# Attention values as whole fp32 products for two experts in the two column halves of the array

## The diff under test

The values v stay whole in fp32 (in the memory of `x1`), and so do the turned probabilities. Chunks of turned probabilities are brought out once: the even ones by ScalarE, the odd ones by VectorE. Values are formed per pair, in four parts spread over four tiles: expert 0 of the pair into the upper 64 output rows (column half 0 of the array), expert 1 into the lower 64 (column half 1), as fp32 products. The turned weights go into the other half of the pair's own PSUM bank. "half" and "join" are gone; VectorE multiplies the values by the weights straight from PSUM, twice (fp32r high, and fp32), and GpSimd keeps the subtraction that makes the low part. Values lag four tiles behind the scores instead of two.

```diff
-    OR = 3
+    OR = 4
+    PT_FROM = [0] + [PT_LAST[4 * q + 3] for q in range(PAIRS)]
+    PTH = PTN // 2
...
-        if n % 2 == 0 and n >= 4:
-            MIXTURE.append(("half", n // 2 - 2))
-        last = [("values", n - 2)] if n >= 2 else []
+        if n % 4 == 0 and n >= 8:
+            MIXTURE.append(("mult", n // 4 - 2))
+        last = [("values", n - 4)] if n >= 4 else []
...
-        if n % 2 == 0 and n >= 4:
-            MIXTURE.append(("join", n // 2 - 2))
         if n % 4 == 3:
             if n >= 7:
-                MIXTURE.append(("share", n // 2 - 2))
+                MIXTURE.append(("share", n // 4 - 1))
...
-        order = [("up", 0), ("half", UNITS - 2), ("join", UNITS - 2), ("values", TILES - 2), ("up", 1), ("values", TILES - 1),
-                 ("half", UNITS - 1), ("join", UNITS - 1), ("up", 2), ("share", UNITS - 1)]
+        order = [("up", 0), ("mult", PAIRS - 2)] + [("values", m) for m in range(TILES - 4, TILES)]
+        order += [("up", 1), ("share", PAIRS - 1), ("up", 2), ("mult", PAIRS - 1)]
...
-        probs_t = x_all[:, :].rearrange("p (u a j c) -> p u a j c", u=2, a=2, j=NC)
+        with nc.sbuf_tensor("probs_t", [P, 4, NC, MT], fp32) as probs_t:
+            pass
+        x_all = sb("x_all", [P, 4 * NC * MT], fp32r)
...
-        vh = sb("vh", [P, NC, EP, 4, HD], fp32r)
+        x1 = sb("x1", [P, NC, DM])
+        v_s = x1[:, :, 0:E * HD]
...
-        def outputs(u):
-            return bank((B_AV, B_ON)[u % 2], MT)
+        def outputs(q):
+            return psum[:, (B_AV, B_ON)[q % 2], 0:MT], psum[:, (B_AV, B_ON)[q % 2], MT:2 * MT]
...  (GpSimd)
-                    g.tensor_tensor(ont[:, q % OR, HI, :], osum[:, q % 2, :], share[:, :], ALU.mult)
-                    g.tensor_tensor(osum[:, q % 2, :], osum[:, q % 2, :], share[:, :], ALU.mult)
                     g.tensor_tensor(ont[:, q % OR, LO, :], osum[:, q % 2, :], ont[:, q % OR, HI, :].bitcast(fp32),
                                     ALU.subtract).then_inc(s["ont_lo"], 1)
...  (ScalarE)
-                        ins = copy(v_high[:, x, :, :, :], ...)
+                        ins = copy(v_s[:, x, :], bank(B_PROJ[n % 4], E * HD))
-                elif step == "turn":
+                elif step == "turn" and n % 2 == 0:
-                    copy(probs_t[:, u % 2, HI, j0:j0 + nj, (n % 2) * P:(n % 2 + 1) * P],
-                         quad(B_PT[x % 2])[:, 0:nj, :]).then_inc(s["pt_hi"], 1)
-                elif step == "half":
-                    copy(osum[to, q % 2, :], outputs(u)[fr, :]).then_inc(s["half_done"], 1)
+                    copy(probs_t[:, u % 4, j0:j0 + nj, (n % 2) * P:(n % 2 + 1) * P],
+                         quad(B_PT[0])[:, 0:nj, :]).then_inc(s["pt_act"], 1)
...  (VectorE)
-                        low(v_low[:, x, :, :, :], v_high[:, x, :, :, :], ...)
-                elif step == "turn":
+                elif step == "turn" and n % 2 == 1:
-                    low(probs_t[:, u % 2, LO, j0:j0 + nj, at], probs_t[:, u % 2, HI, j0:j0 + nj, at],
-                        quad(B_PT[x % 2])[:, 0:nj, :]).then_inc(s["pt_lo"], 1)
+                    vec.tensor_copy(probs_t[:, u % 4, j0:j0 + nj, (n % 2) * P:(n % 2 + 1) * P],
+                                    quad(B_PT[1])[:, 0:nj, :]).then_inc(s["pt_dve"], 1)
-                elif step == "join":
-                    vec.tensor_tensor(osum[rows, u // 2 % 2, :], outputs(u)[rows, :], osum[rows, u // 2 % 2, :],
-                                      ALU.add).then_inc(s["sum_done"], 1)
+                elif step == "mult":
+                    dve.wait_ge(s["share_out"], b * PAIRS + q + 1)
+                    vec.tensor_tensor(ont[:, q % OR, HI, :], outputs(q)[0], share[:, :], ALU.mult).then_inc(s["ont_hi"], 1)
+                    vec.tensor_tensor(osum[:, q % 2, :], outputs(q)[0], share[:, :], ALU.mult).then_inc(s["ont_mul"], 1)
...  (TensorE)
                     if x >= 2:
-                        pe.wait_ge(s["pt_lo"], b * PTN + x - 1)
+                        pe.wait_ge(s[("pt_act", "pt_dve")[x % 2]], b * PTH + x // 2)
...
-                    for j in range(mid) if half == 0 else range(mid, last_j + 1):
+                    for j in range((last_j + 1) * part // 4, (last_j + 1) * (part + 1) // 4):
                         lo_col = P if j == last_j else 0
-                        for a in (HI, LO):
-                            ins = mm(outputs(u)[:, lo_col:MT], vh[:, j, e // 2, 2 * (e % 2):2 * (e % 2) + 2, :].rearrange("p a d -> p (a d)"),
-                                     probs_t[:, u % 2, a, j, lo_col:2 * P],
-                                     start=j == 0 and a == HI, stop=j == last_j and a == LO)
+                        for a in range(2):
+                            rows = slice(HD * a, HD * a + HD)
+                            ins = mm(outputs(q)[0][rows, lo_col:MT], v_s[:, j, (e + a) * HD:(e + a + 1) * HD],
+                                     probs_t[:, (2 * q + a) % 4, j, lo_col:MT], start=j == 0, stop=j == last_j)
...
                 elif step == "share":
-                    pe.wait_ge(s["scl_done"], b * PAIRS + q + 1)
-                    pe.wait_ge(s["sum_done"], b * UNITS + n + 1)
+                    pe.wait_ge(s["scl_done"], b * PAIRS + n + 1)
```

More of the change, by code:

```diff
@@ L94, in build_program @@
     PT_LAST = [max(x for x in range(PTN) if PTC[x][0] == n) + 1 for n in range(TILES)]
+    PT_FROM = [0] + [PT_LAST[4 * q + 3] for q in range(PAIRS)]
+    PTH = PTN // 2
+    assert all(x % 2 == 0 for x in PT_FROM)
     MLPT = NU * FT
@@ L233, in build_program @@
         wo_s = sb("wo_s", [P, 2, EP, DM], fp32r)
-        x_all = sb("x_all", [P, 2 * 2 * NC * MT], fp32r)
+        with nc.sbuf_tensor("probs_t", [P, 4, NC, MT], fp32) as probs_t:
+            pass
+        x_all = sb("x_all", [P, 4 * NC * MT], fp32r)
         xt = x_all[:, 0:2 * KD * T].rearrange("p (a k t) -> p a k t", a=2, k=KD)
-        probs_t = x_all[:, :].rearrange("p (u a j c) -> p u a j c", u=2, a=2, j=NC)
         with nc.sbuf_tensor("raw", [P, 8 * T], fp32) as raw:
@@ L254, in hid @@
             return qk_rows[:, 2 * KD:2 * KD + 2, (m % HR) * MT:(m % HR + 1) * MT]
-        with nc.sbuf_tensor("x1_wide", [P, NC, E * 2 * HD], fp32) as x1_wide:
-            x1 = x1_wide[:, :, 0:DM]
-        vh = sb("vh", [P, NC, EP, 4, HD], fp32r)
-        v_high, v_low = vh[:, :, :, 0:4:3, :], vh[:, :, :, 1:3, :]
+        x1 = sb("x1", [P, NC, DM])
+        v_s = x1[:, :, 0:E * HD]
         with nc.sbuf_tensor("fs", [P, 7 * 512], fp32) as fs:
@@ L268, in build_program @@
         qs_fs = fs[:, 1536:2048].rearrange("p (n t) -> p n t", n=NP)
-        qs_x1 = x1_wide[:, 0, :].rearrange("p (n t) -> p n t", n=NP)
+        qs_x1 = x1[:, :, :].rearrange("p c d -> p (c d)")[:, NC * DM - 512:NC * DM].rearrange("p (n t) -> p n t", n=NP)
         def qs(c, banks):
@@ L332, in build_program @@
             proj_done proj_hi proj_lo gate_sub gate_exp gate_step
-            s_done max_done exp_done pt_done pt_hi pt_lo av_done half_done sum_done rs_fix scl_done
+            s_done max_done exp_done pt_done pt_act pt_dve av_done rs_fix scl_done
             share_done share_out ont_mul ont_hi ont_lo wo_done x1_done st_done ag_done eps_done rstd_done xn_done
@@ L540, in mixture @@
                                     ALU.mult).then_inc(s["scl_done"], 1)
[L541 to L550, removed]
+                elif step == "mult":
+                    q = n
+                    pool.wait_ge(s["ont_mul"], b * PAIRS + q + 1)
                     pool.wait_ge(s["ont_hi"], b * PAIRS + q + 1)
-                    pool.wait_ge(s["ont_mul"], b * PAIRS + q + 1)
                     g.tensor_tensor(ont[:, q % OR, LO, :], osum[:, q % 2, :], ont[:, q % OR, HI, :].bitcast(fp32),
@@ L621, in mixture @@
                             act.wait_ge(s["x1_free"], b + 1)
-                        ins = copy(v_high[:, x, :, :, :],
-                                   bank(B_PROJ[n % 4], E * HD).rearrange("p (k a d) -> p k a d", k=EP, a=2))
+                        ins = copy(v_s[:, x, :], bank(B_PROJ[n % 4], E * HD))
                     ins.then_inc(s["proj_hi"], 1)
@@ L644, in mixture @@
                     act.wait_ge(s["pt_done"], b * PTN + x + 1)
-                    if n % 2 == 0 and j0 == 0 and u >= 2:
-                        act.wait_ge(s["av_done"], b * UNITS + u - 1)
-                    copy(probs_t[:, u % 2, HI, j0:j0 + nj, (n % 2) * P:(n % 2 + 1) * P],
-                         quad(B_PT[x % 2])[:, 0:nj, :]).then_inc(s["pt_hi"], 1)
-                elif step == "half":
[L651 to L655, removed]
-                    copy(osum[to, q % 2, :], outputs(u)[fr, :]).then_inc(s["half_done"], 1)
+                    if u >= 4 and x == PT_FROM[u // 2]:
+                        act.wait_ge(s["av_done"], b * PAIRS + u // 2 - 1)
+                    copy(probs_t[:, u % 4, j0:j0 + nj, (n % 2) * P:(n % 2 + 1) * P],
+                         quad(B_PT[0])[:, 0:nj, :]).then_inc(s["pt_act"], 1)
                 elif step == "share":
```

(54 more changed lines are left out.)

## The program it belongs to

```python
for e in range(E):                       # E = 4, Hd = 64, S = 768
    q = x @ wq[e]; k = x @ wk[e]; v = x @ wv[e]
    scores = np.where(causal, -1e9, scale * (q @ k.transpose(0, 2, 1)))
    a = np.exp(scores - scores.max(-1, keepdims=True))
    a /= a.sum(-1, keepdims=True) + 1e-09
    ye = a @ v @ wo[e]
    for kk in range(K):                  # K = 2
        out += (topk[:, :, kk] == e)[..., None] * w[:, :, kk:kk + 1] * ye
```

## The kernel as it stood

| what | value |
|---|---|
| time, median of 3 | 785.27 us (784.71 to 786.38) |
| profiled execution | 783.06 us, span 781.2 us |
| TensorE (PE) busy | 718.9 us (92%) |
| VectorE (DVE) busy | 473.8 us (61%) |
| ScalarE (ACT) busy | 297.6 us (38%) |
| GpSimd (POOL) busy | 167.5 us (21%) |
| mean granted TensorE clock | 0.989 |
| chain that ended last | PE 70%, DVE 9%, issue 8%, ACT 4%, POOL 4% |

### Its profile

The page is one execution under the profiler, slowest core; times in us unless marked ns, Lnnn a source line. Parts: engine busy times, 40 slices in busy tenths (PEclk is TensorE's granted clock), DMA queues, the critical chain, the costliest instruction groups (busy, mean ns, idle before and its releaser), DMA issues.

```text
span 781.2 us, 17400 instructions
## 1 busy us (share of the span) xinstructions
PE 718.9 (92%) x6320; PEld 665.1 (85%) x6320; DVE 473.8 (61%) x1181; ACT 297.6 (38%) x773; POOL 167.5 (21%) x240
## 2 busy tenths in 40 slices
PE   6779897999998898999999889899999998989998
PEld 5559787999998887899989878799989897879998
DVE  6866875467563688447565478744665558854322
ACT  1124785221212487422211358722112147852211
POOL 6965594100000013300000002421000000331000
PEclk9999999999999999999999999999999999999999
DMA  9996000032633300003533400000533030000000
GB/s 141 171 291 128 1 2 1 1 62 42 100 45 65 82 1 2 1 1 62 82 63 65 100 24 1 2 1 21 82 42 62 2 102 0 2 2 1 21 21 21
DMA packets 120158, 37.43 MB, mean 48 GB/s; under 512 B 114897, under 2 KB 115681, under 8 KB 120065
## 3 DMA queue, kind: packets, MB, share of 16 engines
q1 hardware_dynamic: 116320, 26.36, 21.7%
q0 software_dynamic: 3744, 9.85, 4.1%
HBM read 25.17 MB, written 4.72 MB: 38 GB/s over the span
## 4 chain that ended last, share of the span: by engine, by line
PE 70%; DVE 9%; issue 8%; ACT 4%; POOL 4%; DVEq 0%; ACTq 0%; POOLq 0%
PE psum L1111 19%; PE psum L1125 19%; PE psum L1013 6%; PE psum L1016 3%; PE psum L1050 3%; PE psum L952 3%; PE psum L1086 2%; PE psum L968 2%; PE psum L932 2%; DVE x_all L714 2%; PE psum L1066 2%; ACT x_all L593 2%; PE psum L1033 1%; DVE nm L833 1%; PE psum L1095 1%
## 5 line engine op out<-in xcount | busy, mean ns | idle before, releaser
L1111 PE MATMUL psum<-qk,w 128*128 128x256 f32 x1296 | 184.5, 286 | 0.0
L1125 PE MATMUL psum<-w,qk 128*128 128x384 f32 x864 | 179.1, 344 | 3.0 <-ACT share L593 2.3
L1111 PEld LDWEIGHTS psum<-qk,w 128*128 128x128 f32 x1296 | 168.2, 188 | 3.0 <-issue 1.2
L879 DVE SCALAR_TENSOR_TENSOR qk<-psum,qk 128x256 fp32r<-128x256 f32 x144 | 60.7, 422 | 150.2 <-ACT qk L678 150.1
L1125 PEld LDWEIGHTS psum<-w,qk 128*128 128x128 f32 x864 | 144.9, 188 | 7.8 <-DVE qk L879 3.1
L678 ACT ACTIVATE qk<-psum 128x256 fp32r<-128x256 f32 x144 | 55.3, 384 | 233.8 <-PE psum L1111 233.8
L714 DVE TENSOR_TENSOR x_all<-psum,x_all 128x512 fp32r<-128x512 f32 (+3 forms) x152 | 75.4, 510 | 26.9 <-ACT x_all L593 25.9
L593 ACT ACTIVATE x_all<-psum 128x512 fp32r<-128x512 f32 (+3 forms) x152 | 65.7, 454 | 43.1 <-PE psum L980 26.4
L714 DVE TENSOR_TENSOR qk<-psum,qk 64x384 fp32r<-64x384 f32 (+1 forms) x88 | 48.9, 556 | 43.5 <-ACT qk L593 42.8
L1066 PE MATMUL psum<-x_all,vh 128*128 128x256 f32 (+1 forms) x384 | 66.0, 294 | 4.5 <-ACT share L593 4.0
L638 ACT ACTIVATE px<-psum,nm 128x640 f32<-128x640 f32 (+2 forms) x96 | 60.9, 635 | 20.6 <-DVE nm L833 19.5
(11 more groups left out here) (123 smaller groups left out, 986.1 us busy)
## 6 DMA issues: line engine op xcount, KB each, us to landing
q_swap<-qk SPq DMA_DIRECT2D x32, 192.0 KB, 3.5
ld<-in_alpha_dram SPq DMA_DIRECT2D x24, 192.0 KB, 3.3
ld<-in_q_dram SPq DMA_DIRECT2D x24, 192.0 KB, 4.1
ld<-in_k_dram SPq DMA_DIRECT2D x24, 192.0 KB, 4.6
w_in<-in_moe_w_ch_dram POOLq DMA_DIRECT2D x6, 768.0 KB, 11.1
out_dram<-x_wide POOLq DMA_DIRECT2D x18, 192.0 KB, 2.2
ldv<-in_v_dram SPq DMA_DIRECT2D x24, 96.0 KB, 4.2
ldv<-in_v_dram SPq DMA_DIRECT2D x24, 64.0 KB, 3.5
```

Source lines behind the costliest of these rows:

```text
L879: vec.scalar_tensor_tensor(hid(m)[:, LO, :], bank(B_UP[m % 2], MT), 0.0, hid(m)[:, HI, :].bitcast(fp32), ALU.max, ALU.subtract)\
L1111: ins = mm(bank(B_UP[m % 2], MT), w1[:, wa, kt, f * P:(f + 1) * P], xnt[:, xa, kt, c0:c0 + MT], start=kt == 0 and wa == xa == HI, stop=kt ...
L1125: ins = mm(bank(B_ACC[t], DM), hid(m)[:, ha, t * P:(t + 1) * P], w2[:, wa, f, :], start=f == 0 and ha == wa == HI, stop=f == FT - 1 and wa ...
```

## Forecast, written ahead of the run

The prediction took TensorE's work plus its short waits for VectorE and ScalarE to set an attention tile's period. Gains of 6 us from products and 12 us from waits summed to 18 us: 767 us, within 757 to 780.

## Measured

The kernel now needs 0.79% less time.

The kernel after takes 779.56 us (median), the one before 785.37 us in the same session: ratio 0.9921, 95% interval 0.9900 to 0.9942. About 6 us were gained where 18 were forecast. The profiled execution spans 776.6 us.

A forecast was written before the change was run, and what follows sets the result against it.

The forecast's parts named there:

- The rate of the products: Values in column halves: two fp32 products side by side take 0.427 us for 256 columns, from the linear attention's rate.
- The fear that the halves would not overlap: Values products: without overlap 72 us, 27 more than now, kernel 800 us; chance of slower 0.14.
- 6 us of gain for the products: Values products on TensorE: 45 us before, 39 us taken for the fp32 pairs in column halves.
- The waits that were to go: TensorE's waits before turned weights (join, 7.8 us), values (copied weights, 4.0) and transposes (low parts, 3.3) go or shrink: 15 us.
- 3 us come back: Of the 15 us of TensorE waits saved, 3 return as waits for the exponentials and for the last pair.
- the lateness of the last pair: The last pair's values come later; waits for it and for the exponentials share the 3 us let come back.

## Looking back

### Why the gain was a third of the forecast

The direction was right, the size was not: 6 us instead of 18. The main cause is a term that the sum lacked, the cost of going into the column halves of the array and out again. The values now run there, between full-width scores and transposes, and at every change the weight loads stand idle: 0.17 us going in and 0.39 coming out. There are 76 such visits, 4 for most pairs of experts, and at 0.23 to 0.34 us each they cost 18 to 26 us, as much as the whole forecast gain or more.

- **The rate of the products was right.** Two halves side by side were forecast at 0.427 us for 256 columns; a step with two pairs takes 0.43 us more than a step with one (1.01 against 0.58 us). The fear that the halves would not overlap was unfounded. But that rate came from a stage where many narrow products follow one another; here most steps hold one or two pairs, and the border takes back most of what the overlap gives: of 0.43 us in a step of one pair 0.09 are left. With the halves undone (full width, one product after the other) the kernel took 1.0032 of the time before, only 1.1% more than with them, though its products cost about 36 us more.
- **What a border costs.** From the full-width run 0.34 us, from halving the number of steps (ratio 0.9828) 0.23 us: 18 to 26 us over 76. This is the term that was missing; the forecast set 6 us of gain for the products (they gain 9 by the measured rate), while products and borders together cost 9 to 17 us.
- **The waits that were to go did go, and were worth more than was counted.** TensorE's 7.8, 4.0 and 3.3 us of idle time for the join, the copied weights and the low parts are absent after; the forecast counted these 15 us. The weight loads, whose rows hide less, stood idle 13.4 us before the transposes, 8.5 before the values and 10.8 before the turned weights; after, 6.2 are left before the transposes, and before the other two only the idle time of the borders. That is 26.5 us, an estimate of what the waits had cost. It is luck for the forecast: this error hides half of the missing term.
- **"3 us come back" was mis-sized: 11 to 12 do.** GpSimd's subtraction for the first pairs now stands behind two weight splits of the first batch, so the output projection idles 4.5 us; putting it ahead shortened that batch's stage by 6.4 us, 4.2 of them this wait, while the clock granted in the stage went from 0.94 to 1.00. And the last pair's multiplication stands behind a hidden tile of the MLP on VectorE; one place earlier gave 5.1 us back in the MLP stages. Both were to be read from the order of the steps on those engines, and the prediction named only the lateness of the last pair.
- **The chain closes, within the width of the border's price.** With half the borders and both reorderings the kernel took 0.9691 of the time before, 19 us of stages less than the changed kernel, as summed beforehand. Taking 18 to 26 us of borders and 12 us of new waits out of the 6 us measured, the change would have gained 36 to 44 us gross. About 9 are products and 26.5 the waits by the rows of the weight loads. Some 3.5 us more are the clock of the two profiled executions: before, three of the four attention stages had 0.97 granted on average and took 1.1, 0.9 and 1.5 us longer than the one with 1.00; after, three have 1.00. Together 39 us. No run separated the waits from the clock, so these two shares are read from rows and not shown by an experiment.

### What to carry to other kernels

Price a packed product by its step, not by its stream: count how often the array goes in and out of the packed form, and group the packed work until the border is small. Group it no further than the engines that feed on TensorE can bear: two steps per pair gained, one step lost it all to waits, most of them for the exponentials. Read what a wait costs at the weight loads too, since the products' rows hide short ones. And when work moves in an in-order queue, read what then stands ahead of it in every batch, the first included.

### What the runs showed of the hardware that was not expected

Behind a step in the column halves the weight load of the next full-width product comes late: the loads stand idle 0.39 us after one pair and 0.38 after two. Behind full-width fp32 products, in the kernel with the halves undone, the next load follows with no idle time in the rows (0.73 us of loads from 475.46 us on, the next at 476.22). After the 4.5 us of idle time in the first batch the weight loads of the next products took 0.33 us instead of 0.19. The clock granted in that stage was 0.94 on average against 1.00 in the other three, and the stage was 6.4 us longer than with the wait removed, 2.2 us more than the wait itself.
